# Weighing the first batch's probabilities unsplit, and reordering the slots of a fused attention and two-layer kernel

**Trace summary.** One profiled execution on the slowest core, in us unless ns is written; L12 is line 12 of the kernel. 1 busy time (PEld: TensorE's weight loads), 2 busy tenths in 40 slices (PEclk: granted clock), 3 DMA queues, 4 the chain that ended last, 5 costly groups with the idle time before them and its releaser, 6 DMA issues. The chain is left out here.

```text
span 1248.4 us, 21383 instructions
## 1 busy us (share of the span) xinstructions
PE 1117.8 (90%) x7472; PEld 1052.6 (84%) x7472; DVE 831.3 (67%) x2050; ACT 656.9 (53%) x1229; POOL 583.0 (47%) x649
## 2 busy tenths in 40 slices
PE   4666669989989999899999999949999999999997
PEld 3555559989989999899999999949888998989896
DVE  5888886776677767776751001448787878787785
ACT  3555555656565556566553234545454555555553
POOL 4655636756676667576654444502122222222221
PEclk9777789999999999999999999979999999999999
DMA  4334222121221122221101011530100101010000
GB/s 133 106 99 121 61 69 69 41 64 37 68 83 38 40 64 56 82 56 32 54 11 54 23 46 47 173 101 1 38 13 0 50 0 50 0 50 0 25 0 25
DMA packets 72899, 65.04 MB, mean 52 GB/s; under 512 B 25456, under 2 KB 58224, under 8 KB 72816
## 3 DMA queue, kind: packets, MB, share of 16 engines
q1 hardware_dynamic: 68064, 59.27, 16.5%
q10 hardware_dynamic: 4752, 4.72, 1.2%
HBM read 49.81 MB, written 14.16 MB: 51 GB/s over the span
## 5 line engine op out<-in xcount | busy, mean ns | idle before, releaser
L100 PE MATMUL hidden<-x_hi,w_hi 128*128 128x256 f32 (+1 forms) x960 | 301.2, 314 | 36.6 <-DVE x_lo L564 19.7
L102 PE MATMUL hidden<-x_hi,w_lo 128*128 128x256 f32 (+1 forms) x960 | 293.6, 306 | 0.0
L101 PE MATMUL hidden<-x_lo,w_hi 128*128 128x256 f32 (+1 forms) x960 | 292.7, 305 | 0.0
L787 POOL TENSOR_TENSOR g_lo<-g,g_hi 128x384 fp32r<-128x384 f32 x96 | 97.9, 1020 | 321.7 <-ACT g_hi L796 321.7
L100 PEld LDWEIGHTS hidden<-x_hi,w_hi 128*128 128x128 f32 x960 | 182.9, 191 | 42.2 <-DVE x_lo L564 19.0
L359 POOL TENSOR_SCALAR probs<-probs,inv_sum,flat 128x576 f32<-128x576 f32 x144 | 119.1, 827 | 175.1 <-DVE inv_sum L535 156.5
L101 PEld LDWEIGHTS hidden<-x_lo,w_hi 128*128 128x128 f32 x960 | 183.0, 191 | 3.3
L102 PEld LDWEIGHTS hidden<-x_hi,w_lo 128*128 128x128 f32 x960 | 182.4, 190 | 0.0
L513 DVE TENSOR_SCALAR_CACHE_REDUCE s_neg<-scores 128x576 f32<-128x576 f32 x144 | 108.4, 753 | 109.9 <-PE scores L623 109.1
L433 ACT ACTIVATE probs<-s_neg,neg_top 128x576 f32<-128x576 f32 x144 | 111.2, 773 | 118.9 <-DVE s_neg L513 118.9
L100 PE MATMUL acc<-g_hi,w_hi 128*128 128x256 f32 x576 | 163.1, 283 | 0.7 <-POOL g_lo L377 0.7
(11 more groups left out here) (70 smaller groups left out, 2446.9 us busy)
## 6 DMA issues: line engine op xcount, KB each, us to landing
k_raw<-kT SPq DMA_DIRECT2D x64, 144.0 KB, 2.9
q_raw<-qT SPq DMA_DIRECT2D x64, 144.0 KB, 3.0
x_raw<-x SPq DMA_DIRECT2D x9, 512.0 KB, 4.1
x<-y ACTq DMA_DIRECT2D x9, 512.0 KB, 3.3
x_raw<-x SPq DMA_DIRECT2D x6, 768.0 KB, 5.3
out<-y SPq DMA_DIRECT2D x6, 768.0 KB, 3.9
v_raw<-v SPq DMA_DIRECT2D x32, 128.0 KB, 2.3
probs<-w_in SPq DMA_DIRECT2D x16, 256.0 KB, 2.8
```

Source lines behind the costliest of these rows:

```text
L100: pe.matmul(out, a_hi, b_hi, start=first, stop=False, **flags)
L101: pe.matmul(out, a_hi, b_lo, start=False, stop=False, **flags)
L102: return pe.matmul(out, a_lo, b_hi, start=False, stop=last, **flags)
```

**Old kernel.**

- time, median of 3: 1252.0 us (1250.21 to 1253.72)
- the profiled execution: 1250.2 us, span 1248.4 us
- mean granted clock of TensorE in it: 0.961
- busy: TensorE, VectorE, ScalarE, GpSimd: 1117.8, 831.3, 656.9, 583.0 us
- mean of one: row tops `s_neg<-scores` (VectorE): 753 ns
- mean of one: exponential `probs<-s_neg` (ScalarE): 773 ns
- mean of one: mask `probs<-s_neg,thresh,probs` (VectorE): 886 ns

**Task.**

```python
def _attn_ref(q, k, v, tau):                       # 4, 8, 576, 64
    scores = scale * np.matmul(q, k.transpose(0, 1, 3, 2))
    thresh = np.max(scores, axis=-1, keepdims=True) - tau
    scores = np.where(scores >= thresh, scores, -1000000000.0)
    scores = scores - np.max(scores, axis=-1, keepdims=True)
    attn = np.exp(scores)
    attn = attn / (np.sum(attn, axis=-1, keepdims=True) + 1e-09)
    return np.matmul(attn, v)
...
x = attn_out.transpose(0, 2, 1, 3).reshape(B * S, H * D)
h = x @ w_in;  g = np.maximum(h, 0.0) ** 2;  x = g @ w_out
h = x @ w2_in; g = h * np.tanh(np.log1p(np.exp(h)));  out = g @ w2_out
```

**Change tried.** It does five things. The 36 tiles and 16 chunks of batch 0 are copied out of `pT` once, in float32 (`pt_whole`), and weighed in one float32 product for each 128 keys, with the values as they were loaded; their low parts, the split of their values and the adding of two halves fall away, and their loads take a buffer of two. On TensorE a slot begins with the transposes, then come the scores, the layer's steps and the weighing, which now takes a chunk in the slot in which its last tile is transposed. On VectorE the mask of tile s-1 comes before the row tops of tile s, and the sum of rows follows one slot after the weighing. The weights of the first layer are split every third slot instead of every second, up to slot 47, staged in `w_stage` and `y`, and the layer starts at slot 41 instead of 42. Of most blocks of x, two of the four tiles are split one slot earlier.

```diff
@@ -30,6 +30,10 @@
...
+WHOLE_TILES = HEADS // 2 * PER
+WHOLE_CHUNKS = HEADS * 2
 CHUNK_AT = [(1, 0, 256), (MIXED, 0, 320), (6, 64, 320), (8, 0, 256)]
@@ -40,9 +44,11 @@
...
-BEGIN = [42, 60, 78, 96, 114, 132, 149, 165, 181]
+Y_ONLY = 12
+BEGIN = [41, 59, 77, 95, 113, 131, 148, 164, 180]
 BESIDE = 6
@@ -64,7 +70,7 @@
 def chunk_weighed(s):
-    n = s - LAG - 1
+    n = s - LAG
     if 0 <= n < TILES:
@@ -114,9 +120,17 @@
         def sem(name):
...
+        with nc.sbuf_tensor("pt_whole", [P, QT, 3 * P], F32) as pt_whole, \
+                nc.sbuf_tensor("w_stage", [P, QT, 3 * P], F32) as w_stage:
+            pass
+        pt_hi = sb("pt_hi", [P, QT, 3 * P], F32R)
+        pt_lo = sb("pt_lo", [P, QT, 3 * P], F32R)
         q_raw = sb("q_raw", [P, SEQ])
         k_raw = sb("k_raw", [P, SEQ])
-        v_raw = sb("v_raw", [P, QT, HD])
+        v_raw = sb("v_raw", [P, 2, QT + 1, HD])
@@ -145,8 +157,15 @@
...
+        def on_y(f):
+            return f % 2 == 0 or f >= Y_ONLY
         def w_raw(f):
-            return (y, x_raw)[f % 2][:, :, :].rearrange("p t n -> p (t n)")
+            return (y if on_y(f) else w_stage)[:, :, :].rearrange("p t n -> p (t n)")[:, 0:2 * DM]
+        def loads_up_to(f):
+            return 32 * sum(on_y(e) == on_y(f) for e in range(f + 1))
         def w2_raw(f):
@@ -215,10 +234,13 @@
...
         QUERIES_AT = {s + 1: h for s, h in KEYS_AT.items()}
-        VALUES_AT = {PER * (h // 2) + (5 if h % 2 else 1): h for h in range(BATCH * HEADS)}
-        WEIGHTS_AT = {2 * f + 1: f for f in range(FT)}
+        VALUES_AT = {PER * (h // 2) + (5 if h % 2 else 1): h for h in range(HEADS, BATCH * HEADS)}
+        LOAD_VALUES_AT = {PER * (h // 2 - 1) + (12 if h % 2 else 8): h for h in range(2, HEADS + 2)}
+        LOAD_VALUES_AT.update({s: h + 2 for s, h in VALUES_AT.items() if h + 2 < BATCH * HEADS})
+        WEIGHTS_AT = {3 * f + 1 + (1 if f >= Y_ONLY else 0): f for f in range(FT)}
         SECOND_AT = {BEGIN[-1] + f + 3: f for f in range(FT)}
-        SPLIT_AT = {BEGIN[b] - 1: b for b in range(NB1)}
+        SPLIT_AT = {BEGIN[b] - 1: (b, range(0 if b in (0, BESIDE) else 2, DT)) for b in range(NB1)}
+        SPLIT_AT.update({BEGIN[b] - 2: (b, range(2)) for b in range(NB1) if b not in (0, BESIDE)})
         READ_AT = {BEGIN[b + 1] + (0 if b + 1 < BESIDE else 1): b for b in range(NB1 - 1)}
@@ -236,12 +258,15 @@
...
             def load_v(h):
-                if h > 0:
-                    sp.wait_ge(v_ready, h)
-                sp.dma_start(v_raw[:, 0:QT - 1, :],
+                if 2 <= h < HEADS + 2:
+                    sp.wait_ge(out_ready, 2 * h - 2)
+                if h >= HEADS + 2:
+                    sp.wait_ge(v_ready, h - 1 - HEADS)
+                sp.dma_start(v_raw[:, h % 2, 0:QT - 1, :],
                              v[h * SEQ:h * SEQ + 512, :].rearrange("(t p) d -> p t d", p=P)
-                             ).then_inc(v_loaded, 16)
-                sp.dma_start(v_raw[HD:P, QT - 1, :], v[h * SEQ + 512:(h + 1) * SEQ, :]).then_inc(v_loaded, 16)
+                             ).then_inc(v_loaded[h % 2], 16)
+                sp.dma_start(v_raw[HD:P, h % 2, QT - 1, :], v[h * SEQ + 512:(h + 1) * SEQ, :]
+                             ).then_inc(v_loaded[h % 2], 16)
             def store(c):
@@ -260,14 +285,15 @@
...
             def load_weights(f):
-                if f >= 2:
-                    sp.wait_ge(w_in_low, f - 1)
-                    sp.wait_ge(w_out_low, f - 1)
+                before = f - 2 if f <= Y_ONLY else f - 1
+                if before >= 0:
+                    sp.wait_ge(w_in_low, before + 1)
+                    sp.wait_ge(w_out_low, before + 1)
                 raw = w_raw(f)
...
                              w_in.rearrange("(t p) f -> p t f", p=P)[:, :, f * P:(f + 1) * P]
-                             ).then_inc(w_loaded[f % 2], 16)
-                sp.dma_start(raw[:, DM:2 * DM], w_out[f * P:(f + 1) * P, :]).then_inc(w_loaded[f % 2], 16)
+                             ).then_inc(w_loaded[on_y(f)], 16)
+                sp.dma_start(raw[:, DM:2 * DM], w_out[f * P:(f + 1) * P, :]).then_inc(w_loaded[on_y(f)], 16)
             def load_second_weights(f):
@@ -283,22 +309,19 @@
             def load_x(b):
...
                     sp.wait_ge(stored[parity], stored_up_to(chunks_before(b), parity))
-                if b == 0:
-                    sp.wait_ge(w_in_low, FT)
-                    sp.wait_ge(w_out_low, FT)
-                else:
+                if b > 0:
                     sp.wait_ge(x_split, DT * b)
...
             load_qk(0)
-            sp.wait_ge(v_clear, 1)
             sp.dma_start(tau1[:, :], tau[0:1, 0:1].to_broadcast([P, 1])).then_inc(tau_loaded, 16)
...
             load_weights(0)
+            load_qk(1)
             load_weights(1)
-            load_qk(1)
+            load_v(1)
             x_due = 0
@@ -314,10 +337,14 @@
...
                     load_qk(QUERIES_AT[s] + 1)
-                if s in VALUES_AT and VALUES_AT[s] + 1 < BATCH * HEADS:
-                    load_v(VALUES_AT[s] + 1)
-                if s in WEIGHTS_AT and WEIGHTS_AT[s] + 2 < FT:
-                    load_weights(WEIGHTS_AT[s] + 2)
+                if s in LOAD_VALUES_AT:
+                    load_v(LOAD_VALUES_AT[s])
+                if s in WEIGHTS_AT:
+                    f = WEIGHTS_AT[s]
+                    if f + 2 <= Y_ONLY:
+                        load_weights(f + 2)
+                    if Y_ONLY <= f < FT - 1:
+                        load_weights(f + 1)
                 if s == BEGIN[-1]:
@@ -327,7 +354,8 @@
...
         def _(pool):
-            pool.memset(v_raw[0:HD, QT - 1, :], 0.0).then_inc(v_clear, 1)
+            pool.memset(v_raw[0:HD, :, QT - 1, :], 0.0).then_inc(v_clear, 1)
+            pool.memset(v_raw[:, :, QT, :], 0.0).then_inc(v_clear, 1)
             pool.memset(q_split[:, 0, SEQ:SEQ + HD].bitcast(F32), 0.0).then_inc(q_clear, 1)
@@ -411,13 +439,15 @@
...
             def high_values(h):
-                act.wait_ge(v_loaded, 32 * (h + 1))
-                if h >= 2:
+                act.wait_ge(v_loaded[h % 2], 32 * (h // 2 + 1))
+                if h == HEADS:
+                    act.wait_ge(v_clear, 2)
+                if h >= HEADS + 2:
                     act.wait_ge(out_ready, 2 * h - 2)
-                copy(v_split[:, h % 2, :, 0:HD], v_raw[:, :, :]).then_inc(v_high, 1)
+                copy(v_split[:, h % 2, :, 0:HD], v_raw[:, h % 2, 0:QT, :]).then_inc(v_high, 1)
             def high_weights(f):
-                act.wait_ge(w_loaded[f % 2], 32 * (f // 2 + 1))
+                act.wait_ge(w_loaded[on_y(f)], loads_up_to(f))
                 copy(w_tile(w_hi, f), w_raw(f)).then_inc(w_high, 1)
             def high_second_weights(f):
@@ -436,13 +466,13 @@
             def high_probs(n):
...
                 act.wait_ge(pT_ready, n + 1)
-                copy(pt_hi[:, :, at:at + P], pT_tile).then_inc(pT_high, 1)
+                pt = pt_whole if n < WHOLE_TILES else pt_hi
+                copy(pt[:, :, at:at + P], pT_tile).then_inc(pT_high, 1)
             def move_low_rows(c):
...
                 act.wait_ge(out_ready, c + 1)
-                if c > 0:
-                    act.wait_ge(out_summed, c)
+                act.wait_ge(out_summed, c)
                 copy(o_low[:, 0:w], outs[HD:P, 0:w]).then_inc(low_moved, 1)
             def rectify(i):
@@ -457,11 +487,11 @@
...
-            def high_x(b):
+            def high_x(b, tiles):
                 act.wait_ge(x_loaded, 16 * (b + 1))
...
                     act.wait_ge(hidden_ready, FT * (b - 1))
-                for t in range(DT):
+                for t in tiles:
                     copy(x_hi[:, b % 2, t, :], x_raw[:, t, :]).then_inc(x_high, 1)
             def read_acc(b):
@@ -477,14 +507,12 @@
...
             for s in range(SLOTS):
-                c = chunk_weighed(s)
-                if c is not None:
-                    if s < TILES:
-                        exponential(s)
+                c = chunk_weighed(s - 1)
+                if c is not None and c >= WHOLE_CHUNKS:
                     move_low_rows(c)
...
                     high_probs(s - LAG)
-                if c is None and s < TILES:
+                if s < TILES:
                     exponential(s)
@@ -499,7 +527,7 @@
...
                 if s in SPLIT_AT:
-                    high_x(SPLIT_AT[s])
+                    high_x(*SPLIT_AT[s])
                 if s in READ_AT:
@@ -544,7 +572,11 @@
...
                     dve.wait_ge(stored[c % 2], stored_up_to(c - 1, c % 2))
-                dve.wait_ge(low_moved, c + 1)
+                if c < WHOLE_CHUNKS:
+                    dve.wait_ge(out_ready, c + 1)
+                    dve.tensor_copy(o_sum[:, c % 2, 0:w], outs[0:HD, 0:w]).then_inc(out_summed, 1)
+                    return
+                dve.wait_ge(low_moved, c + 1 - WHOLE_CHUNKS)
                 dve.tensor_tensor(o_sum[:, c % 2, 0:w], outs[0:HD, 0:w], o_low[:, 0:w], ALU.add
@@ -558,8 +590,8 @@
...
```

(63 more changed lines are left out.)

**Outcome.** The kernel now needs 1.7% less time.

The changed kernel takes 1229.4 us, median of 4 (1228.4 to 1231.35), against 1251.1 beside it: a ratio of 0.9825, interval 0.9804 to 0.9846. That is 22 us faster. I had predicted 1226, with 1206 to 1246.

The account below looks back on a forecast made before the run. Until the first layer, about 187 us, VectorE works 147 us and TensorE 112; afterwards TensorE is busy 472 of 493 us. Sum: 1252 - 17 (attention alone) - 2 (earlier layer) - 4 - 3 (waits) = 1226 us, range 1206 to 1246.

Parts of the forecast that it names:

- VectorE is relieved, and the attention alone gets shorter: Attention before the first layer: 36 tiles' low parts cost VectorE 29 us; about 17 us of it gained.
- a loss of 12: Attention alone: the part of VectorE's 29 us given back, through VectorE's loop and the longer whole weighing, leaving 17.
- The 2 us for the layer beginning one slot earlier: Start of the first layer: beginning one slot earlier gains 2 us.
- The loop of tops, exponential and mask: Attention alone: tops, exponential, mask and small operations stand in one loop of 3.1 to 3.4 us; slots before took 4.4.
- The price of the unsplit weighing: TensorE, batch 0: a whole chunk of 256 takes 0.9 us at the fp32 transposes' rate; split form 1.3 us.
- the 10 us of gain that went with that price: Attention alone: if four-pass FP32 makes a chunk cost 2.1 us, this part's gain shrinks to about 10 us.
- The strongest way to end slower: Half-clock weighing delays scores 2.5 us in four slots of nine: 40 us against 26 gained, about 1266 us; slower 0.09.
- Beside the layer, 7 us from shorter waits: TensorE's waits beside the layer: splitting two of four x tiles a slot earlier takes 4 us, weighing last 3.

**Why the prediction was right, and where it was right by luck.**

The main cause of the measured 22 us is the unsplit form of batch 0, in the stage where the attention runs alone. With the orders of before put back (TensorE: scores, weighing of the slot before, transposes; VectorE: row tops ahead of the mask), the unsplit form takes 1214.7 us and the split form 1243.7: there the form is worth 29 us. The rest of the change (splits spread, the layer one slot earlier, ScalarE's order) is worth about 7.5 us, 1251.3 against 1243.7; as the kernel with the split form and the old orders scatters from 1239.1 to 1250.7 us, this is known only as 5 to 10. And the two new orders cost 1229.4 - 1214.7 = 14.7 us. The sum, 29 + 7.5 - 14.7, is the measured 22. The parts depend on each other: in the new orders the form is worth 54 us (1283.6 against 1229.4), and with the split form the new orders cost 40 (1283.6 against 1243.7).

**VectorE is relieved, and the attention alone gets shorter: right in kind, too large.** I predicted 17 us for it, 29 us of VectorE's work less a loss of 12. Measured behind equal work, at the start of slot 40, it is 12.7 us (174.4 to 161.6). The 2 us for the layer beginning one slot earlier were too small: 5.6 us went behind the last scores, with one step less to do there, and the stretch from slot 40 to the last scores took the step in without getting longer (465.9 and 465.5 us). I had put the loss on two terms: the loop, in which VectorE masks a tile before it takes the next tile's tops, and the longer weighing. The loop belongs to VectorE's new order, and the two orders together cost 14.7 us. The longer weighing is already inside the 29 us that the form is worth. With both orders put back the layer started at 154.3 us, and a chunk of 320 took 2.69 us at full clock, much as in the changed kernel (2.77).

**The loop of tops, exponential and mask: right in kind.** Opening it alone, by taking the tops first again, started the layer 6.7 us earlier, at 163.1. The same edit made the stage beside the layer 70 us longer (457.3 to 527.5): with transposes first on TensorE the scores come late, and VectorE must use that wait for the mask. TensorE's order put back alone cost 12.1 us in the first stage and gave 12.3 in the second. So the two orders belong together: either of them alone is worse than both (1234.6 and 1293.7 against 1229.4). But the kernel with neither, at 1214.7, is better than all three.

**The price of the unsplit weighing: too low.** I took 0.9 us for a chunk of 256, from the rate of the transposes; the trace shows 2.24, against 1.30 for the split form. The Trainium skill (FP8 and Floating Point Precision, TensorE Precision Notes) gives true FP32 four passes, and the estimate from that was 2.1 us: the trace is close to it. With the 10 us of gain that went with that price the sum would have been 1233 us, as near to the measured 1229.4 as 1226 was. The rate of a transpose was the wrong neighbour for a product. TensorE had some room for it: before, it was busy 106 of 166 us from 20 us to the layer's start. What the longer weighing cost in time was not measured apart.

**The strongest way to end slower, weighing at the half clock that holds back the scores for 40 us: in part real, and much smaller.** Nine of the sixteen chunks ran partly at the low clock. One of 320 took 4.05 us, where 2.77 is its time at full clock, and one of 256 took 3.6 instead of 2.24. Over all sixteen this makes about 11 us, an estimate from the starts on TensorE. But the mean clock from 20 us to the layer's start rose from 0.79 to 0.85, with TensorE busy 76% of that stretch instead of 64%. The larger danger was elsewhere: the new orders with the split form took 1283.6 us, with the clock at 0.66. There transposes, scores, tops and low part stood in one ring of 3.7 us, and of 6.8 us in the slots with a weighing, which stood in it too. The unsplit form opens this ring, as the next transposes and the weighing wait only for ScalarE's copy. I had costed the parts one by one.

**Beside the layer, 7 us from shorter waits: wrong.** The step that failed is the one that took a wait's total as what is to be gained by removing it. From 168 us (before: 184) to 700 us the waits for x fell from 16.0 to 3.0 us, more than I forecast; the waits for the low part of the probabilities and before the weighing rose from 7.3 to 19.8, where I had forecast less. The sum stayed at 23.3 and 23.7 us, and the stage, with one tile and one step more, went from 454.4 to 457.3. The new waits have one place. From 205 us on they come once in nine slots: before the weighing in the slot in which the layer leaves out its first product (as 1.03 us at 250.0), and before the transposes behind the slot in which it leaves out the second (as 1.16 us at 259.0). In these slots TensorE has less to do, and VectorE's chain, as I read it, ends too late for it, whatever comes last in the chain. With x split all at once the time was 1227.8 us, so the spreading gave nothing. Why the waits for x go without it, in the new orders, stays open: with the old orders and the spread they go too.

That 1226 came so near to 1229.4 has luck in it. Between the two profiled executions, 18.8 us apart, the attention alone gave 12.7 us where 17 were forecast; the rest gave 6.1 where 9 were forecast, but from another place, the end of the layer and not its waits. And the 12 us of loss lie near the 14.7 that the orders cost, though they were not worked out from the rings of waits: the same orders cost 40 us with the split form.

**What to carry to other kernels.**

An order of operations within a slot is not good or bad by itself: draw the ring of waits through all engines, and see which member is the last one in. A change that takes work out of the ring and one that reorders it must be timed apart, and in both combinations; here the reordering ate half of the gain. A stage's border that moves with the change, as the layer's start did, is no measure of the stage: compare behind equal work. The total of a wait in the profile is no promise: where an engine is late by a chain, removing the last link can merely rename the wait.

**What the runs showed of the hardware.**

A float32 product of 128 by 128 weights and 256 columns is two instructions in the trace. Five such products took 2.24 us at full clock, 1.7 times the 1.30 us of the ten float32r products that they replaced.

VectorE's mask reads two tensors from SBUF. In the changed kernel it takes 0.81 us in the median and up to 1.96. All 20 of its 144 masks that took over 1.2 us overlap an operation of GpSimd on two tensors, as here:

```profile
73.94 1.77 POOL L392 TENSOR_TENSOR w_lo<-w_stage,w_hi 128x512 fp32r<-128x512 f32 x1 [0.70 <-ACT w_hi L430]
74.49 1.83 DVE L552 SCALAR_TENSOR_TENSOR probs<-s_neg,thresh,probs 128x576 f32<-128x576 f32 x1
```

The Trainium skill (GPSIMD Engine Reference, Specifications) says that GpSimd and VectorE share their way into SBUF and contend where a VectorE instruction has two SBUF inputs; this pair of rows agrees, at one microsecond for this mask. Overlap alone does not lengthen the mask: 92 of the 124 short ones overlap such an operation too. No run here took it away.

The granted clock of TensorE differed with the order of operations in a slot, for the same products. From 20 us to the layer's start it was 0.92 with the old orders and the unsplit form, and 0.85 with the new orders. With the split form it was 0.76 with the old orders and 0.66 with the new ones. The share of idle time does not sort these: TensorE was idle 24% of the stretch at 0.92 and at 0.85 alike, and 34% of it at 0.89, with TensorE's order alone put back. What sets them apart was not found. A low clock has its price beside the waits: of the 15.5 us between the first two, 11.9 are longer work on TensorE and 3.6 are idle time.
